# Storing attention rows from SyncE's DMA queue, two units late, in place of GpSimd's queue

## Chip, cores and metric

One core of one Trainium2 chip. The metric is device microseconds of one launch, as the median of several executions.

## What is computed

Three stages in a row, all in fp32 (arrays `x` of 2304 rows by 512):

```python
# attention, B=4, H=8, S=576, DH=64; heads 0-3 masked to a local band, heads 4-7 to a stride of 32
scores = scale * q @ k.T
mask_local   = (rel >= 0) & (rel < 32)
mask_strided = (rel >= 0) & (pos_k % 32 == pos_q % 32)
x = softmax(where(mask, scores, -1e9)) @ v          # rows (b, s), columns (h, d)
# mixture of 8 experts, one expert for each row
e_idx = argmax(x @ w_gate); gate_w = softmax(x @ w_gate)[e_idx]; eom = sigmoid(x @ w_output_gate)
x = gate_w * eom[e_idx] * (relu(x @ w1[e_idx]) @ w2[e_idx])
# gated dense layer
xn = x / sqrt(mean(x * x) + 1e-6) * rms_g
out = (silu(xn @ w_gate2) * (xn @ w_val)) @ w_out
```

## The kernel before

Attention is cut into 14 units for each batch, 56 in all: 6 tiles of 96 query rows for the four local heads, and 8 classes of 72 rows for the four strided heads. The engines run a software pipeline over the units: SyncE issues three loads for a unit (q, k, v), TensorE transposes q and k four units ahead, forms scores two units ahead, transposes the probabilities and weighs the values; VectorE takes the row maxima, copies the transposed probabilities out and normalises into `x_out`, a ring of 7 buffers; ScalarE copies and takes exponentials; GpSimd scales the maxima (`scale_max`) and stores the finished rows to `x_rows` in DRAM. SyncE issues the q and k loads of a unit 10 units ahead of the step it stands at and the loads of v 6 units ahead, each held back by a wait on TensorE that says the input buffer is free. When the rows are in DRAM, SyncE loads them back as 18 tiles `x_g` for the routing: 9 tiles when two batches are stored, 4 after three, 5 after all four. Then come the routing on VectorE, the experts and the dense layer.

Of the kernel before, what the change touches and what calls it, by code (L numbers as in the profile page):

```python
# [27 lines left out]
P = 128  # L28

B, H, S, DH = 4, 8, 576, 64  # L30
HL = H // 2
STRIDE = 32
STEPS = S // STRIDE
QT = 96
TILES = S // QT
CLASSES = 8
CT = S // CLASSES
UNITS = TILES + CLASSES
NU = B * UNITS
QKB = 7  # L40
VB = 7
LEAD = 4
QK_AHEAD = QKB + LEAD - 1
QSB = 4
XO = 7
# [6 lines left out]
D = H * DH  # L52
E, F = 8, 1024
NT = N // P
# [24 lines left out]
def build(nc, q, k, v, w_gate, w_eom, w1, w2, v_gate, v_val, v_out, rms_g, out):  # L79
    ctx = ExitStack()  # L80
    with ctx:
# [27 lines left out]
        c = Region(CONST, ARENA)  # L109
# [57 lines left out]
        x_out = w("x_out", [P, XO, HL * DH])  # L167
# [53 lines left out]
        o = Region(STAGE, WORK - n_t_size * 4)  # L221
# [3 lines left out]
        X = nc.dram_tensor("x_rows", (N, D), FP32).ap()  # L225
# [5 lines left out]
        def sem(name):  # L231
            return ctx.enter_context(nc.semaphore(name))
# [28 lines left out]
        attn_copied = sem("attn_copied")  # L261
        x_stored = [sem(f"x_stored{i}") for i in range(XO)]
# [63 lines left out]
        def unit(j):  # L326

            if j >= TILES:
                return False, j - TILES, CT, CT, mask_stride
            return True, j, QT, P, mask_first if j == 0 else mask_local  # L330


        def v_rows(j):

            return v_local[:, j, :, :] if j < TILES else v_class[:, j - TILES, :, :]


        def class_rows(ap, i):

            return ap.rearrange("o h (i c) d -> c i (o h) d", c=CLASSES)[i]  # L340
# [6 lines left out]
        def key0(t):  # L347
            return max(t * QT - (P - QT), 0)
# [4 lines left out]
        def _(sp):  # L353
            def pinned(ap):

                sp.lower_ap_dma(ap)
                return ap


            def load_qk(b, j, w, wait=True):  # L360
                local, t, nq, _, _ = unit(j)
                if local:
                    rows = [src[b, 0:HL, t * QT:(t + 1) * QT, :].rearrange("o h p d -> p (o h) d") for src in (q, k)]
                else:
                    rows = [class_rows(src[b, HL:H, :, :], t) for src in (q, k)]
                rows = [pinned(src) for src in rows]
                if wait:

                    sp.wait_ge(qkT_ready, w - (QKB - 1))
                for n in range(2):  # L370
                    dst = qk_in[0:nq, j % QKB, n, :].rearrange("p (h d) -> p h d", h=HL)
                    sp.dma_start(dst, rows[n]).then_inc(qk_loaded[j % QKB], 16)

            def load_v(b, j, n, wait=True):
                local, t, _, nk, _ = unit(j)
                if local:
                    rows = v[b, 0:HL, key0(t):key0(t) + P, :].rearrange("o h p d -> p (o h) d")
                else:
                    rows = class_rows(v[b, HL:H, :, :], t)
                rows = pinned(rows)  # L380
                if wait:

                    sp.wait_ge(attn_ready, n - VB + 1)
                sp.dma_start(v_rows(j)[0:nk, :, 0:DH], rows).then_inc(v_loaded[j], 16)
# [16 lines left out]
            ONE = lambda b: slice(b, b + 1) if isinstance(b, int) else bass.ds(b, 1)  # L401


            def early_half(ch, first):

                rows = w1[0:1, ch * D // 2 + first * P:ch * D // 2 + (first + 1) * P, :].rearrange("o p n -> p (o n)")
                n = CH // 2
                sp.dma_start(stage[:, 2 + ch, first * n:(first + 1) * n], rows)\
                  .then_inc(stage_loaded[2 + ch] if first else early_loaded[ch], 16)

            def loads(base_b, n0, j, qk=True, values=True):

                b_of = lambda ahead: base_b((j + ahead) // UNITS)
                if qk:
                    load_qk(b_of(QK_AHEAD), (j + QK_AHEAD) % UNITS, n0 + QK_AHEAD)
                if values:
                    load_v(b_of(VB - 1), (j + VB - 1) % UNITS, n0 + VB - 1)

            for w in range(QKB):
                if w == TILES:  # L420

                    sp.wait_ge(v_zero, 1)
                load_qk(ONE(0), w, w, wait=False)
                load_v(ONE(0), w, w, wait=False)
            for w in range(QKB, QK_AHEAD + 1):
                load_qk(ONE(0), w, w)
            with sp.Fori(0, B - 1) as b:
                for j in range(1, UNITS + 1):
                    loads(lambda o: ONE(b + o), b * UNITS + j, j)
            def load_x(t):  # L430

                sp.dma_start(x_g[t][:, :], X[t * P:(t + 1) * P, :]).then_inc(x_loaded[t], 16)

            def rows_stored(batches):
                for i in range(XO):
                    sp.wait_ge(x_stored[i], 16 * batches * UNITS // XO)

            for j in range(1, UNITS - VB + 1):
                loads(lambda o: ONE(B - 1), (B - 1) * UNITS + j, j, qk=j + QK_AHEAD < UNITS)
                if 2 <= j < 6:  # L440
                    early_half(*divmod(j - 2, 2))
                if j == 6:
                    for n, src in enumerate((w_gate, w_eom)):
                        sp.dma_start(gates[:, :, n * E:(n + 1) * E], src.rearrange("(c p) e -> p c e", p=P))\
                          .then_inc(gates_in, 16)
                    sp.dma_start(g_row[:, :], rms_g.rearrange("(o d) -> o d", o=1).to_broadcast([P, D]))\
                      .then_inc(gates_in, 16)
            for batches, tiles in ((2, range(0, 2 * S // P)), (3, range(2 * S // P, 3 * S // P)),
                                   (B, range(3 * S // P, NT))):
                rows_stored(batches)  # L450
                for t in tiles:
                    load_x(t)
            for ch in range(2, EC):
                expert_chunk(ONE(0), ch, ch, before=ch - 1)

# [29 lines left out]
        def _(pool):  # L485
# [35 lines left out]
            pool.iota(own_no[:, :], [[0, 1]], base=0, channel_multiplier=1,  # L521
                      allow_small_or_imprecise_dtypes=True).then_inc(cst, 1)

            def store(b, j, n):
                local, t, nq, _, _ = unit(j)

                pool.wait_ge(attn_copied, n + 1)
                rows = X.rearrange("(b s) d -> b s d", b=B)[slice(b, b + 1) if isinstance(b, int) else bass.ds(b, 1)]
                if local:
                    dst = rows[:, t * QT:(t + 1) * QT, 0:HL * DH].rearrange("o s d -> (o s) d")  # L530
                else:
                    dst = rows[:, :, HL * DH:D].rearrange("o (i c) d -> c (o i) d", c=CLASSES)[t]
                pool.dma_start(dst, x_out[0:nq, j % XO, :]).then_inc(x_stored[j % XO], 16)  # L533

            def scale_max(j, n):
                _, _, nq, _, _ = unit(j)
                r = j % 2
                pool.wait_ge(raw_max_ready, n + 1)
                if not (isinstance(n, int) and n < 2):

                    pool.wait_ge(probs_ready, n - 1)
                pool.tensor_tensor(neg_max[0:nq, r, :], raw_max[0:nq, r, :], scales[0:nq, :], ALU.mult)\  # L542
                    .then_inc(max_ready, 1)

            def attn_step(b, n, j, more=True):

                if more:
                    scale_max((j + 2) % UNITS, n + 2)
                store(b if j else b - 1, (j - 1) % UNITS, n - 1)

            pool.wait_ge(scales_set, 1)
            scale_max(0, 0)
            scale_max(1, 1)
            scale_max(2, 2)
            with pool.Fori(0, B - 1) as b:
                for j in range(1, UNITS + 1):
                    attn_step(b + j // UNITS, b * UNITS + j, j % UNITS)
            for n in range((B - 1) * UNITS + 1, NU):
                attn_step(B - 1, n, n % UNITS, more=n + 2 < NU)
            store(B - 1, UNITS - 1, NU - 1)  # L560


            def pick_ids(s, ring):
# [89 lines left out]
            with pool.Fori(1, NM) as mm:  # L653
                for t in range(MTT):
                    i, ahead = mm * MTT + t, (t + 1) % MTT
# [10 lines left out]
        def _(act):  # L666
# [5 lines left out]
            def copy_qkT(j, w, first=False):  # L672

                local, t, nq, _, _ = unit(j)
                act.wait_ge(qkT_ready, w + 1)
                if not first:

                    act.wait_ge(scores_ready, w - QSB + 1)
                src = ps[:, j % 2, 0:4 * nq].rearrange("p (c s) -> p c s", c=4)
                dst = qk_local[:, :, t * QT:(t + 1) * QT] if local else qk_class[:, t % QSB, :, :]  # L680
                act.activation(dst, src, ACT.Copy).then_inc(qkT_copied, 1)
# [913 lines left out]
```

## Time and profile before

| what | value |
|---|---|
| median of 3 executions | 969.27 us (968.53 to 971.8) |
| the profiled execution's own time | 970.38 us |
| span of the profiled execution | 968.7 us |
| TensorE busy in the span | 923.4 us (95%) |
| TensorE's share of the chain that ended last | 94% |
| stretch of 50 to 100 us (attention): TensorE, VectorE, ScalarE, GpSimd busy | 48.84, 41.42, 33.62, 18.40 us |
| granted clock and DMA share there | 1.00 and 0.74 |
| 32 + 24 stores of rows by GpSimd | 0.53 us each, first at 17.4, last at 126.2 us; 2.0 to 7.0 us to landing |
| 18 loads of `x_g` by SyncE | first issued at 114.1, last at 131.3 us; 2.7 to 8.0 us to landing |
| transposes of `x_g` on TensorE | 123.1 to 139.8 us |

The span is one execution seen by the hardware profiler. Busy times are sums over an engine's instructions; the instructions by which SyncE issues a DMA do not count as busy and appear on its queue ("SPq") in the timeline. The chain is followed back from the last instruction, at each step to whatever released it.

### The profile page before, as it was taken

What the parts mean: (1) busy time and instruction counts of PE and PEld (TensorE: products, weight loads), DVE (VectorE), ACT (ScalarE), POOL (GpSimd) and SP (SyncE); (2) the same over time, 40 slices, a digit from 0 to 9 for tenths busy, and PEclk for the clock granted to TensorE, in tenths of its full rate; (3) what the DMA queues carried; (4) which work ended last, traced back from release to release, by engine and by line L of the source; (5) the groups of instructions that cost most, each with busy time, mean ns of one, the idle gap of its engine ahead of it and who ended that gap; (6) DMA issues with size and microseconds to landing.
All of it is one profiled execution on the core that took longest, in us unless ns stands there. A gap on an engine that the chain in (4) does not pass through costs nothing.

```text
span 968.7 us, 17081 instructions
## 1 busy us (share of the span) xinstructions
PE 923.4 (95%) x5584; PEld 808.3 (83%) x5585; DVE 448.2 (46%) x757; ACT 329.8 (34%) x771; POOL 244.3 (25%) x298
## 2 busy tenths in 40 slices
PE   9999983999999999999849999999999999999998
PEld 6888862788888888888639999999999999999997
DVE  5888878715616566281037333333333333233222
ACT  5666660444444444444322122112112122211111
POOL 2333342535546566463220000000000000000000
PEclk9999995999999999999969999999999999999999
DMA  7777862815335366162031000000001001000000
GB/s 166 180 179 179 252 241 80 318 53 217 120 134 211 130 217 205 55 209 84 22 119 44 12 23 33 12 22 32 6 16 43 0 22 43 0 0 11 23 1 33
DMA packets 94404, 90.72 MB, mean 94 GB/s; under 512 B 65088, under 2 KB 65536, under 8 KB 94368
## 3 DMA queue, kind: packets, MB, share of 16 engines
q1 hardware_dynamic: 84640, 67.68, 22.8%
q0 software_dynamic: 6128, 16.01, 5.3%
q10 hardware_dynamic: 3600, 6.57, 1.8%
q8 instruction: 21, 0.34, 0.1%
q14 instruction: 15, 0.12, 0.0%
HBM read 74.23 MB, written 16.00 MB: 93 GB/s over the span
## 4 chain that ended last, share of the span: by engine, by line
PE 94%; DVE 2%; ACT 1%; DMA 1%; issue 1%; POOL 0%; ACTq 0%; DVEq 0%; POOLq 0%
PE ps L1524 31%; PE ps L1542 15%; PE ps L1447 15%; PE ps L1431 15%; PE ps L1295 3%; PE ps L1273 3%; PE ps L1283 2%; PE ps L1459 2%; PE ps L1249 2%; PE ps L1407 1%; PE ps L1263 1%; PE ps L1501 1%; PE ps L1339 1%; PE ps L1351 1%; PE ps L1237 1%
## 5 line engine op out<-in xcount | busy, mean ns | idle before, releaser
L1524 PE MATMUL ps<-n_t,arena 128*128 (+1 forms) x1728 | 315.4, 337 | 1.4 <-DVE n_t L1168 1.4
L1524 PEld LDWEIGHTS ps<-n_t,arena 128*128 128x128 f32 x1728 | 305.7, 189 | 8.2 <-DVE n_t L1168 1.8
L1542 PE MATMUL ps<-arena,u_split 128*128 128x512 f32 x648 | 164.0, 397 | 0.9 <-DVE u_split L1181 0.9
L1447 PE MATMUL ps<-arena,h_t 128*128 x600 | 146.8, 399 | 3.7 <-POOL h_t L585 3.7
L1431 PE MATMUL ps<-arena,x_t 128*128 x600 | 146.9, 402 | 3.5 <-issue 1.8
L998 DVE CAST arena<-stage 128x2048 fp32r<-128x2048 f32 x39 | 66.5, 1705 | 171.9 <-PE ps L1447 167.7
L1542 PEld LDWEIGHTS ps<-arena,u_split 128*128 128x128 f32 x648 | 119.7, 188 | 24.2 <-ACT u_split L873 1.3
L1431 PEld LDWEIGHTS ps<-arena,x_t 128*128 128x128 f32 x600 | 113.9, 193 | 27.0 <-issue 4.1
L1447 PEld LDWEIGHTS ps<-arena,h_t 128*128 128x128 f32 x600 | 111.7, 190 | 29.5 <-issue 6.7
L1174 DVE TENSOR_TENSOR act_u<-act_u,ps 128x384 f32<-128x384 f32 x72 | 39.8, 553 | 185.2 <-ACT act_u L862 185.2
L585 POOL TENSOR_TENSOR h_t<-h_raw_t,h_t 128x512 fp32r<-128x512 f32 x50 | 89.3, 1788 | 129.0 <-ACT h_raw_t L798 128.6
L862 ACT ACTIVATE act_u<-ps 128x384 f32<-128x384 f32 x72 | 35.3, 491 | 195.4 <-PE ps L1524 195.3
L1001 DVE TENSOR_TENSOR arena<-stage,arena 128x2048 fp32r<-128x2048 f32 x39 | 100.4, 2575 | 1.3
L636 POOL COPY y_ids<-dest 128x1 uint32 (+1 forms) x19 | 3.4, 183 | 284.2 <-PE ps L1501 281.9
L873 ACT ACTIVATE u_split<-act_u 128x384 fp32r<-128x384 f32 x72 | 37.8, 525 | 98.2 <-DVE act_u L1176 98.2
L1181 DVE TENSOR_TENSOR u_split<-act_u,u_split 128x384 fp32r<-128x384 f32 x72 | 40.2, 559 | 46.4 <-ACT u_split L873 46.4
L691 ACT ACTIVATE probs<-ps,neg_max 72x72 f32<-72x72 f32 (+1 forms) x224 | 56.7, 335 | 1.3 <-POOL neg_max L542 1.3
L806 ACT ACTIVATE ps<-ps 128x512 f32<-128x512 f32 x25 | 14.6, 582 | 115.4 <-PE ps L1447 115.4
L785 ACT ACTIVATE h_raw<-ps 128x512 f32<-128x512 f32 x50 | 30.6, 613 | 59.0 <-PE ps L1431 59.0
L533 POOL DMA_DIRECT2D x_rows<-x_out x56 | 29.6, 529 | 67.1 <-DVE x_out L956 66.1
L1168 DVE TENSOR_TENSOR n_t<-ps,n_t 128x512 fp32r<-128x512 f32 x18 | 12.4, 691 | 63.2 <-ACT n_t L853 63.2
L1176 DVE TENSOR_TENSOR act_u<-act_u,ps 128x384 f32<-128x384 f32 x72 | 39.9, 554 | 2.5
(166 smaller groups left out, 870.6 us busy)
## 6 DMA issues: line engine op xcount, KB each, us to landing
stage<-in_moe_w_dram SPq DMA_DIRECT2D x30, 1024.0 KB, 5.1
y_slots<-y_out ACTq DMA_DIRECT2D x25, 256.5 KB, 2.7
x_g<-x_rows SPq DMA_DIRECT2D x18, 256.0 KB, 5.0
out_dram<-o_buf SPq DMA_DIRECT2D x18, 256.0 KB, 2.0
v_local<-in_v_dram SPq DMA_DIRECT2D x24, 128.0 KB, 3.0
stage<-in_moe_w_gate_dram SPq DMA_DIRECT2D x3, 1024.0 KB, 5.0
stage<-in_moe_w_val_dram SPq DMA_DIRECT2D x3, 1024.0 KB, 5.2
stage<-in_moe_w_out_dram SPq DMA_DIRECT2D x3, 1024.0 KB, 5.7
```

What stands on the lines that cost most here:

```text
L585: pool.tensor_tensor(h_t[:, 1, rows, :], h_raw_t[:, rows, :], h_t[:, 0, rows, :].bitcast(FP32), ALU.subtract).then_inc(h_low, 1)
L691: last = act.activation(probs[0:nq, j % 2, ch, 0:nk], ps[0:nq, 2 + 2 * (j % 2) + ch // 2, at:at + nk], ACT.Exp, bias=neg_max[0:nq, j % 2, ...
L873: act.activation(u_split[:, j % 2, 0, :], act_u[:, j % 2, :], ACT.Copy).then_inc(u_high, 1)
L998: dve.tensor_copy(high, stage[:, place, :]).then_inc(high_ready, 1)
L1001: dve.tensor_tensor(low, stage[:, place, :], high.bitcast(FP32), ALU.subtract)\
L1174: dve.tensor_tensor(act_u[:, r, :], act_u[:, r, :], ps[:, r, 0:MT], ALU.mult).then_inc(gated, 1)
L1176: dve.tensor_tensor(act_u[:, r, :], act_u[:, r, :], ps[:, 2 + r, 0:MT], ALU.mult).then_inc(u_ready, 1)
L1181: dve.tensor_tensor(u_split[:, r, 1, :], act_u[:, r, :], u_split[:, r, 0, :].bitcast(FP32), ALU.subtract).then_inc(u_low, 1)
L1431: last = mm_(ps[:, f, :], x_t[:, pa, cc, :], arena[:, bass.ds(off + col, 512)], start=cc == 0 and n == 0, stop=cc == KD - 1 and n == 2)
L1447: last = mm_(ps[:, 6, :], h_t[:, pa, cc, :], arena[:, bass.ds(off + col, 512)], start=cc == 0 and n == 0, stop=cc == KF - 1 and n == 2)
L1524: last = mm_(ps[:, 2 * n + j % 2, 0:MT], arena[:, col:col + P], rows, start=cc == 0 and i == 0, stop=cc == KD - 1 and i == 2)
L1542: last = mm_(ps[:, 4 + t, :], u_split[:, j % 2, pa, t * P:(t + 1) * P], arena[:, at + pb * CH:at + pb * CH + 512], start=j == 0 and i == 0 ...
```

## The change

GpSimd's `store` goes to SyncE. In the loop over units SyncE issues the loads of unit j and then the store of unit j - 2; GpSimd keeps the scaling of the maxima alone. At the end of attention the stores of the last 7 units stand between the loads of `x_g`.

```diff
@@ -422,11 +422,25 @@
                     sp.wait_ge(v_zero, 1)
                 load_qk(ONE(0), w, w, wait=False)
                 load_v(ONE(0), w, w, wait=False)
+            def store(b, j, n):
+                local, t, nq, _, _ = unit(j)
+                rows = X.rearrange("(b s) d -> b s d", b=B)[b]
+                if local:
+                    dst = rows[:, t * QT:(t + 1) * QT, 0:HL * DH].rearrange("o s d -> (o s) d")
+                else:
+                    dst = rows[:, :, HL * DH:D].rearrange("o (i c) d -> c (o i) d", c=CLASSES)[t]
+                dst = pinned(dst)
+
+                sp.wait_ge(attn_copied, n + 1)
+                sp.dma_start(dst, x_out[0:nq, j % XO, :]).then_inc(x_stored[j % XO], 16)
+
             for w in range(QKB, QK_AHEAD + 1):
                 load_qk(ONE(0), w, w)
+            loads(ONE, 1, 1)
             with sp.Fori(0, B - 1) as b:
-                for j in range(1, UNITS + 1):
+                for j in range(2, UNITS + 2):
                     loads(lambda o: ONE(b + o), b * UNITS + j, j)
+                    store(ONE(b + (j - 2) // UNITS), (j - 2) % UNITS, b * UNITS + j - 2)
             def load_x(t):
 
                 sp.dma_start(x_g[t][:, :], X[t * P:(t + 1) * P, :]).then_inc(x_loaded[t], 16)
@@ -435,9 +449,11 @@
                 for i in range(XO):
                     sp.wait_ge(x_stored[i], 16 * batches * UNITS // XO)
 
-            for j in range(1, UNITS - VB + 1):
-                loads(lambda o: ONE(B - 1), (B - 1) * UNITS + j, j, qk=j + QK_AHEAD < UNITS)
-                if 2 <= j < 6:
+            last = (B - 1) * UNITS
+            for j in range(2, UNITS - VB + 1):
+                loads(lambda o: ONE(B - 1), last + j, j, qk=j + QK_AHEAD < UNITS)
+                store(ONE(B - 1), j - 2, last + j - 2)
+                if j < 6:
                     early_half(*divmod(j - 2, 2))
                 if j == 6:
                     for n, src in enumerate((w_gate, w_eom)):
@@ -445,11 +461,19 @@
                           .then_inc(gates_in, 16)
                     sp.dma_start(g_row[:, :], rms_g.rearrange("(o d) -> o d", o=1).to_broadcast([P, D]))\
                       .then_inc(gates_in, 16)
-            for batches, tiles in ((2, range(0, 2 * S // P)), (3, range(2 * S // P, 3 * S // P)),
-                                   (B, range(3 * S // P, NT))):
-                rows_stored(batches)
-                for t in tiles:
-                    load_x(t)
+            store(ONE(B - 1), UNITS - VB - 1, last + UNITS - VB - 1)
+            rows_stored(2)
+            for t in range(2 * S // P):
+                load_x(t)
+            for j in range(UNITS - VB, UNITS):
+                store(ONE(B - 1), j, last + j)
+                if j == UNITS - 4:
+                    rows_stored(3)
+                    for t in range(2 * S // P, 3 * S // P):
+                        load_x(t)
+            rows_stored(B)
+            for t in range(3 * S // P, NT):
+                load_x(t)
             for ch in range(2, EC):
                 expert_chunk(ONE(0), ch, ch, before=ch - 1)
 
@@ -521,17 +545,6 @@
             pool.iota(own_no[:, :], [[0, 1]], base=0, channel_multiplier=1,
                       allow_small_or_imprecise_dtypes=True).then_inc(cst, 1)
 
-            def store(b, j, n):
-                local, t, nq, _, _ = unit(j)
-
-                pool.wait_ge(attn_copied, n + 1)
-                rows = X.rearrange("(b s) d -> b s d", b=B)[slice(b, b + 1) if isinstance(b, int) else bass.ds(b, 1)]
-                if local:
-                    dst = rows[:, t * QT:(t + 1) * QT, 0:HL * DH].rearrange("o s d -> (o s) d")
-                else:
-                    dst = rows[:, :, HL * DH:D].rearrange("o (i c) d -> c (o i) d", c=CLASSES)[t]
-                pool.dma_start(dst, x_out[0:nq, j % XO, :]).then_inc(x_stored[j % XO], 16)
-
             def scale_max(j, n):
                 _, _, nq, _, _ = unit(j)
                 r = j % 2
@@ -542,22 +555,14 @@
                 pool.tensor_tensor(neg_max[0:nq, r, :], raw_max[0:nq, r, :], scales[0:nq, :], ALU.mult)\
                     .then_inc(max_ready, 1)
 
-            def attn_step(b, n, j, more=True):
-
-                if more:
-                    scale_max((j + 2) % UNITS, n + 2)
-                store(b if j else b - 1, (j - 1) % UNITS, n - 1)
-
             pool.wait_ge(scales_set, 1)
             scale_max(0, 0)
             scale_max(1, 1)
-            scale_max(2, 2)
             with pool.Fori(0, B - 1) as b:
-                for j in range(1, UNITS + 1):
-                    attn_step(b + j // UNITS, b * UNITS + j, j % UNITS)
-            for n in range((B - 1) * UNITS + 1, NU):
-                attn_step(B - 1, n, n % UNITS, more=n + 2 < NU)
-            store(B - 1, UNITS - 1, NU - 1)
+                for j in range(2, UNITS + 2):
+                    scale_max(j % UNITS, b * UNITS + j)
+            for n in range((B - 1) * UNITS + 2, NU):
+                scale_max(n % UNITS, n)
 
 
             def pick_ids(s, ring):
```

## Rows read from the trace of the kernel before

**Rows 1.** Waits by engine, 10 to 130 us: waiter, releaser: us in total, times, longest.
```profile
POOL x_rows L533 <- DVE x_out L956: 66.1, 55, 1.7
...
ACT probs L691 <- POOL neg_max L542: 1.3, 2, 0.8
...
PE ps L1295 <- DVE x_out L956: 1.1, 2, 0.6
```

**Rows 2.** Waits of SyncE's queue, 50 to 100 us, same columns.
```profile
SPq L384 <- PE ps L1295: 9.9, 21, 1.3
```

**Rows 3.** Timeline of SyncE's queue, 10 to 46 us: start, duration, instruction.
```profile
30.08 0.43 SPq L384 DMA_DIRECT2D v_local<-in_v_dram  x1
30.70 0.35 SPq L372 DMA_DIRECT2D qk_in<-in_q_dram  x1
31.15 0.43 SPq L372 DMA_DIRECT2D qk_in<-in_k_dram  x1
31.76 0.39 SPq L384 DMA_DIRECT2D v_local<-in_v_dram  x1
```

## Prediction

> TensorE bounds attention: in the stretch of 50 to 100 us it is busy for 48.84 of 50 us. The change takes the issue of 56 stores, 0.53 us each, from GpSimd and gives them to SyncE. On GpSimd they are not on the path. Most of its time ahead of a store is a wait for finished rows, and the two engines that could feel a late GpSimd barely do: ScalarE waits 1.3 us in all for the scaled maxima, TensorE 1.1 us for normalised rows [rows 1]. So at most about 1 to 2 us can be won there, and I expect less than 1.
>
> What the change adds falls on SyncE, whose queue is nearly full. A unit takes about 2.08 us (some 24 units in 50 us), and in that stretch the queue waits 9.9 us, or 0.41 us a unit [rows 2]; three loads issued back to back take 1.68 us from one unit's v load to the next [rows 3]. A store should cost what a v load does, 0.62 us from its start to the next issue [rows 3]. That sum, 2.3 us, is up to 0.2 us above a unit's period, and 42 units of it make SyncE late by up to 8 us. The q and k loads run six units, about 12 us, ahead of their use and take some 3 us to land, so the lateness should be absorbed, and the last batch, with few q and k loads, lets SyncE catch up before the loads of x_g begin. At the end the last store is issued and lands about when it did. I count +0.7 us in all.
>
> The strongest way to the other side: SyncE's lateness eats the whole lead, TensorE starves late in the third batch, and the last x_g tiles come late too, which costs 5 us and ends at 975 us.
>
> I predict 970.0 us, range 966.5 to 976.0; chances: faster 0.15, within 0.3% 0.52, slower 0.33.

## The result and the profile after

The changed kernel takes 977.12 us (median of 4 executions, 976.2 to 977.88) against 969.66 us before (4 executions): ratio 1.0074, 95% interval 1.0054 to 1.0094. It is slower by 7.5 us, above the range that was given. The profiled execution has a span of 975.3 us against 968.7 us.

Below, lines L384 (load of v) and L372 (loads of q and k) are the same in both kernels; L435 is the new store. The first fence holds the waits of the engines in the kernel after, 10 to 130 us (waiter, releaser: us in total, times, longest), beside [rows 1].

```profile
DVE x_out L961 <- DMA x_rows<-x_out: 2.7, 1, 2.7
...
PE ps L1254 <- DMA qk_in<-in_k_dram: 2.4, 1, 2.4
ACT probs L696 <- POOL neg_max L555: 2.1, 2, 1.6
DVE gates_split L993 <- DMA g_row<-in_moe_rms_g_dram: 1.5, 1, 1.5
...
PE ps L1300 <- DVE x_out L961: 0.5, 1, 0.5
```

GpSimd's 66.1 us of waiting in front of its stores is gone, and with it nothing on the path. New are three waits for transfers, one each: VectorE for the store of a buffer it wants to write again, TensorE for a k load, VectorE for `g_row`. None of them stood in the kernel before.

The waits of SyncE's queue, 50 to 100 us, beside [rows 2]:

```profile
SPq L372 <- PE ps L1254: 1.1, 4, 0.3
SPq L384 <- PE ps L1300: 0.6, 2, 0.3
SPq L435 <- DVE x_out L961: 0.2, 1, 0.2
```

9.9 us of waiting have become 1.9. SyncE is all but full. One unit of it in the timeline of its queue (start, duration, instruction), beside [rows 3]:

```profile
96.50 0.39 SPq L384 DMA_DIRECT2D v_local<-in_v_dram  x1
97.08 0.34 SPq L435 DMA_DIRECT2D x_rows<-x_out  x1
97.62 0.31 SPq L372 DMA_DIRECT2D qk_in<-in_q_dram  x1
98.03 0.42 SPq L372 DMA_DIRECT2D qk_in<-in_k_dram  x1
98.63 0.40 SPq L384 DMA_DIRECT2D v_local<-in_v_dram  x1
```

The store costs 0.54 us from its start to the next issue, and this unit takes 2.13 us. Over the 28 units from the issue of v for unit 14 to that of unit 42, SyncE takes (94.32 - 32.73) / 28 = 2.20 us a unit, while the rest of the kernel finishes a unit every 2.03 us (VectorE's writes of `x_out`, 44.41 to 101.19 us). The starts of some v loads, from the timelines of all kernels of this study:

| v load of unit | before | after | loop's stores back on GpSimd | last batch's stores back on GpSimd | two units in one store | first weights by GpSimd |
|---|---|---|---|---|---|---|
| 14 | 30.08 | 32.73 | 30.84 | 32.86 | 30.78 | 32.46 |
| 28 | 57.85 | 64.69 | 58.57 | 65.00 | 59.62 | 64.24 |
| 42 | 86.26 | 94.32 | 86.99 | 94.59 | 86.66 | 94.02 |
| 55 | 113.43 | 122.50 | 114.57 | 123.58 | 113.77 | 122.44 |
| start of the last `x_out` write (VectorE) | 125.48 | 132.79 | 127.77 | 134.33 | 125.28 | 138.67 |

Until 114 us the lateness costs nothing: VectorE's write of `x_out` for unit 49 starts at 115.03 us before and at 114.79 after. Then it is due all at once. The last k load, that of unit 55, was issued at 104.47 us before; the kernel after issues it at 113.01, and TensorE runs into it. In both kernels it stands behind the first of the half-megabyte loads of weights (L408). Timeline of SyncE's queue before, 100 to 150 us:

```profile
103.58 0.41 SPq L408 DMA_DIRECT2D stage<-in_moe_w_dram  x1
...
104.47 0.43 SPq L372 DMA_DIRECT2D qk_in<-in_k_dram  x1
```

and after, 95 to 150 us:

```profile
112.05 0.43 SPq L408 DMA_DIRECT2D stage<-in_moe_w_dram  x1
...
113.01 0.42 SPq L372 DMA_DIRECT2D qk_in<-in_k_dram  x1
...
113.94 0.40 SPq L435 DMA_DIRECT2D x_rows<-x_out  x1
```

TensorE transposes this load before the change without a wait (its timeline before, 100 to 150 us):

```profile
116.14 0.42 PE L1249 MATMUL ps<-ident,qk_in 72*128 72x72 f32 x4
```

Timeline of TensorE after, 113 to 134 us (what ended the idle time in brackets):

```profile
115.36 0.70 PE L1300 MATMUL ps<-v_class,probs_t 128*72 128x65 f32 x8
118.46 0.74 PE L1254 MATMUL ps<-ident,qk_in 72*128 72x72 f32 x4 [2.40 <-DMA qk_in<-in_k_dram]
...
120.56 1.15 PE L1300 MATMUL ps<-v_class,probs_t 128*72 128x65 f32 x8
```

VectorE stands still at the same time, because the store of the buffer that unit 50 needs (unit 43's) was issued only at 113.94 us; later it waits for `g_row`. Timeline of VectorE, 110 to 150 us:

```profile
119.14 0.42 DVE L961 TENSOR_TENSOR x_out<-ps,rinv 72x256 f32<-72x256 f32 x1 [2.68 <-DMA x_rows<-x_out]
...
126.55 0.20 DVE L993 CAST gates_split<-gates 128x64 fp32r<-128x64 f32 x1 [1.47 <-DMA g_row<-in_moe_rms_g_dram]
```

After the stall TensorE's granted clock falls. Busy times by stretch after (stretch, its length, then PE, PEld, DVE, ACT, POOL busy with counts, granted clock, DMA share, GB/s):

```profile
114.00:116.00 2.00, 2.00 (x32) 1.74 (x30) 1.86 (x6) 1.40 (x6) 0.39 (x2) 1.00 0.95 275
116.00:118.00 2.00, 0.06 (x1) 0.00 (x0) 0.35 (x3) 0.00 (x0) 0.00 (x0) 0.97 0.98 314
118.00:120.00 2.00, 1.54 (x14) 1.29 (x14) 0.42 (x1) 0.76 (x4) 0.00 (x0) 0.50 1.04 302
...
128.00:130.00 2.00, 1.93 (x14) 1.79 (x13) 1.01 (x5) 0.00 (x0) 0.00 (x0) 0.50 0.96 309
130.00:132.00 2.00, 2.00 (x16) 2.00 (x14) 0.30 (x1) 1.31 (x3) 0.00 (x0) 0.61 0.91 320
```

The kernel before keeps a granted clock of 1.00 through all of these stretches. Three of its own:

```profile
106.00:108.00 2.00, 2.00 (x34) 1.82 (x30) 1.83 (x6) 1.49 (x7) 0.73 (x2) 1.00 0.97 300
...
116.00:118.00 2.00, 2.00 (x32) 1.76 (x31) 1.75 (x6) 1.37 (x6) 1.03 (x4) 1.00 1.02 341
118.00:120.00 2.00, 1.93 (x27) 1.51 (x26) 1.72 (x7) 0.94 (x4) 0.94 (x3) 1.00 1.01 304
```

From the chain of what ended last, 108 to 150 us, of the kernel after (start, us, what):

```profile
113.94 5.11 DMA x_rows<-x_out
119.14 0.43 DVE x_out L961
...
120.94 5.59 DMA g_row<-in_moe_rms_g_dram
126.55 0.21 DVE gates_split L993
...
134.57 4.77 DMA x_rows<-x_out
...
142.34 5.44 DMA x_g<-x_rows
147.82 0.66 PE ps L1344 x4
```

Where mostly TensorE's own work filled the chain before, four transfers of about 5 us now stand in it, each issued late by SyncE.

### The profile page after: what moved, and what is told of

It is laid out like the page before. It is cut to its first block, busy times and chain, and to the rows that moved or that the text cites. A ratio compares the mean times of both kernels' runs of the same rounds, so it can differ in the third digit from the quotient of the medians.

```text
span 975.3 us, 17076 instructions
## 1 busy us (share of the span) xinstructions
PE 926.5 (95%) x5584; PEld 811.5 (83%) x5585; DVE 449.4 (46%) x757; ACT 329.8 (34%) x771; POOL 212.9 (22%) x242
## 4 chain that ended last, share of the span: by engine, by line
PE 91%; DMA 3%; DVE 2%; ACT 1%; issue 1%; SPq 1%; POOL 0%; ACTq 0%; DVEq 0%; POOLq 0%
PE ps L1529 31%; PE ps L1547 15%; PE ps L1452 15%; PE ps L1436 14%; PE ps L1300 3%; PE ps L1278 3%; PE ps L1288 2%; PE ps L1464 2%; PE ps L1254 2%; PE ps L1412 1%; DMA x_rows<-x_out 1%; PE ps L1268 1%; PE ps L1506 1%; DMA g_row<-in_moe_rms_g_dram 1%; DMA x_g<-x_rows 1%
## 5 line engine op out<-in xcount | busy, mean ns | idle before, releaser
L1436 PE MATMUL ps<-arena,x_t 128*128 x600 | 144.5, 397 | 3.5 <-issue 1.8
L936 DVE TENSOR_REDUCE raw_max<-ps 72x4 f32<-72x288 f32 (+1 forms) x56 | 31.0, 554 | 15.8 <-PE ps L1278 15.2
```

The lines of the kernel that those rows point to most:

```text
L1436: last = mm_(ps[:, f, :], x_t[:, pa, cc, :], arena[:, bass.ds(off + col, 512)], start=cc == 0 and n == 0, stop=cc == KD - 1 and n == 2)
```

## Experiments

Two theories. Theory 1: the fourth issue a unit makes SyncE late, and the lateness is paid in the last batch. Theory 2: it is the order in the last batch, where the rows stand in one queue with the half-megabyte loads of the first weights and the loads of `x_g`.

### The loop's stores back on GpSimd

GpSimd stores the rows of the first three batches as in the kernel before, SyncE those of the last batch as in the kernel after (with semaphores of its own for each queue).

```diff
-            loads(ONE, 1, 1)
             with sp.Fori(0, B - 1) as b:
-                for j in range(2, UNITS + 2):
+                for j in range(1, UNITS + 1):
                     loads(lambda o: ONE(b + o), b * UNITS + j, j)
-                    store(ONE(b + (j - 2) // UNITS), (j - 2) % UNITS, b * UNITS + j - 2)
...
             with pool.Fori(0, B - 1) as b:
-                for j in range(2, UNITS + 2):
-                    scale_max(j % UNITS, b * UNITS + j)
+                for j in range(1, UNITS + 1):
+                    scale_max((j + 2) % UNITS, b * UNITS + j + 2)
+                    store(b, (j - 1) % UNITS, b * UNITS + j - 1)
...
```

> GpSimd stores the rows of the first three batches again, SyncE those of the last batch, in the changed order. Theory 1 (lateness): with four issues a unit SyncE needs 2.1 to 2.2 us where the engines need 2.04, so it enters the last batch 8 us late, and q, k, x_out and the later loads come late there; without the stores in the loop SyncE enters the last batch on time (its load of v for unit 49 near 101 us, not 109), TensorE does not starve, and the time is 968 to 972 us. Theory 2 (order): it is enough that in the last batch the rows stand in one queue with half-megabyte loads of weights and the loads of x_g; that order is kept, so the time stays at 975 to 978 us.

Measured: 970.01 us, ratio 0.9998 (0.9983 to 1.0014) to the kernel before. v of unit 42 is issued at 86.99 us, 0.7 us later than before, and neither TensorE nor VectorE waits for a transfer at the end of attention. The whole loss is gone with the order in the last batch unchanged, so theory 2 falls. In the profiled execution attention still ends 2.3 us later than before: 0.7 us of it stood there already at unit 49 (115.77 against 115.03 us), and in the rest TensorE's granted clock falls to 0.50 from 124 to 126 us, though no engine waits for a transfer. The median does not show it; this execution, at 971.94 us, was the slowest of ten.

### The last batch's stores back on GpSimd

The other half: SyncE stores in the loop, GpSimd in the last batch, where SyncE's order is that of the kernel before.

```diff
-            last = (B - 1) * UNITS
             for j in range(2, UNITS - VB + 1):
                 loads(lambda o: ONE(B - 1), (B - 1) * UNITS + j, j, qk=j + QK_AHEAD < UNITS)
-                store(ONE(B - 1), j - 2, last + j - 2)
...
-            for n in range((B - 1) * UNITS + 2, NU):
-                scale_max(n % UNITS, n)
+            for n in range((B - 1) * UNITS + 2, NU + 3):
+                if n < NU:
+                    scale_max(n % UNITS, n)
+                if n - 3 >= (B - 1) * UNITS:
+                    store(B - 1, (n - 3) % UNITS, n - 3)
```

> The other half: SyncE stores the rows of the first three batches, GpSimd those of the last. Theory 1 (lateness): SyncE still enters the last batch about 8 us late, so the k load of unit 55 and the load of g_row still come late; only VectorE's wait for x_out goes. 974 to 978 us. Theory 2 (order in the last batch): nothing of the last batch's rows is in SyncE's queue any more, so 968 to 971 us.

Measured: 978.87 us, ratio 1.009 (1.0061 to 1.0119), a little above the forecast 974 to 978. From its waits, 112 to 130 us:

```profile
PE ps L1265 <- DMA qk_in<-in_k_dram: 2.6, 1, 2.6
DVE gates_split L1004 <- DMA g_row<-in_moe_rms_g_dram: 1.9, 1, 1.9
```

VectorE's wait for `x_out` is gone, as forecast, but TensorE's for the k load and VectorE's for `g_row` stay. The lateness from the loop is enough for the whole loss; the wait for the row buffer is not needed for it.

### Two units' rows in one store

All rows still go through SyncE's queue at the changed places, but the rows of two neighbouring units go out by one instruction: 8 issues a batch, not 14, and the same bytes.

```diff
             def store(b, j, n):
+                if j % XO in (0, 2, 4):
+                    return
+                two = 1 if j % XO == XO - 1 else 2
...
-                sp.dma_start(dst, x_out[0:nq, j % XO, :]).then_inc(x_stored[j % XO], 16)
+                at = j % XO + 1 - two
+                sp.dma_start(dst, x_out[0:nq, at:at + two, :]).then_inc(x_stored[at], 16)
```

> All rows still go through SyncE's queue at the changed places, but two units' rows by one instruction (8 issues in place of 14 for a batch, the same bytes). Theory 1 (lateness by the number of issues): SyncE needs about 1.57 + 8/14 * 0.55 = 1.9 us a unit, under 2.04, keeps up, and the time is 968 to 973 us. Theory 2 (order and bytes in one queue): bytes and order are the same, so 975 to 978 us.

Measured: 970.82 us, ratio 1.0004 (0.9988 to 1.0019). Waits of its SyncE queue, 50 to 100 us:

```profile
SPq L384 <- PE ps L1305: 2.3, 7, 0.7
SPq L440 <- DVE x_out L966: 1.1, 4, 0.4
SPq L372 <- PE ps L1259: 0.5, 3, 0.2
```

SyncE waits 3.9 us again and so is no longer full, and it enters the last batch 0.4 us late instead of 8.1. With the stores in the same queue and with the same bytes, the loss follows the number of issues.

### The first weights by GpSimd

As after, but GpSimd issues the four half-megabyte loads of the first expert's weights, the two gate loads and `g_row`, first at 103.3 and last at 113.1 us, nearly when the kernel before issued them (103.58 and 112.87 us).

```diff
-                if j < 6:
-                    early_half(*divmod(j - 2, 2))
-                if j == 6:
...
             for n in range((B - 1) * UNITS + 2, NU):
                 scale_max(n % UNITS, n)
+                j = n - 2 - (B - 1) * UNITS
+                if 2 <= j < 6:
+                    early_half(*divmod(j - 2, 2))
+                if j == 6:
...
```

> As changed, but the four half-megabyte loads of weights, the two of the gates and that of g_row are issued by GpSimd, so they no longer stand ahead of SyncE's q, k and stores in its queue, nor take its time. SyncE is still 8 us late at the start of the last batch. Theory 1 (lateness): the lead of the loads is used up, but a load then lands about 3 us after its issue and no longer 5.4, just in time; most of the stall at 116 us goes, and x_g is still a few us late: 971 to 975 us. If lateness alone did it, whatever stands ahead in the queue, the time stays at 976 to 978 us. Theory 2 (order): 968 to 971 us.

Measured: 981.0 us, ratio 1.0115 (1.0082 to 1.0148), slower than all three forecasts. From its timelines of SyncE's queue (108 to 150 us) and of TensorE (110 to 118 us):

```profile
112.97 3.16 SPq L372 DMA_DIRECT2D qk_in<-in_k_dram  x1
116.17 0.47 SPq L384 DMA_DIRECT2D v_class<-in_v_dram  x1
```

```profile
113.67 0.44 PE L1286 MATMUL ps<-ident,probs 72*72 72x72 f32 x4
117.64 0.59 PE L1298 MATMUL ps<-v_class,probs_t 128*72 128x65 f32 x3 [3.53 <-DVE x_out L959]
```

The weights come on time and SyncE's own transfers late, so they meet: the DMA engines are full (share 1.01 from 110 to 115 us), SyncE hangs in one issue for 3.16 us, and VectorE waits 5.2 us in two waits for stores of rows. TensorE's 3.53 us come from the longest of these waits: by the chain that ended last, the store in question was issued at 109.16 us and took 7.82 us to land. Taking the weights out of SyncE's queue alone did not help its own transfers; but the run also moved the weights to an earlier time, so how much of a landing time is the queue and how much the shared engines is not shown.

## Why the prediction was wrong

The forecast was 970.0 us (966.5 to 976.0), 0.7 us above the kernel before; 977.12 us were measured, 7.5 above it.

**The main cause.** SyncE has too many DMAs to issue. With a store beside the three loads of each unit (one of the 56 pieces of attention) its queue needs 2.20 us a unit where the kernel finishes one every 2.03. Its waits, the slack that was left in it, have fallen from 9.9 to 1.9 us in the stretch of 50 to 100 us, and by unit 42 it is 94.32 - 86.26 = 8.1 us later than before. That is paid at the end of attention: the last k load is issued at 113.01 us and not at 104.47, TensorE wants it at 116.1 and gets it at 118.5, and attention ends 7.3 us later. When only the stores of the looped three batches went back to GpSimd, the kernel took 970.0 us (ratio 0.9998); when only those of the last batch did, 978.9 us. With all stores on SyncE but two units in one instruction, the same bytes by 8 issues a batch in place of 14, it took 970.8 us (ratio 1.0004).

**Right: nothing was to be won at GpSimd.** The stores there were not on the path, and the loop ran at the same pace without them: VectorE's write of unit 49 starts at 115.03 us before and 114.79 after.

**Right: the term for SyncE.** It was forecast that four issues take up to 2.3 us and that SyncE falls up to 8 us behind over the loop. Measured: 2.20 us a unit and 8.1 us. Two sizes behind it were a little high, 2.30 against 2.20 us for the four issues and 2.08 against 2.03 us for a unit; that their difference came out at some 0.2 us all the same is in part luck. The Trainium skill says in "DMA: Bandwidth & Descriptors", section "Issuing engines are not separate DMA queues", that issuing from several engines saves only the time a sequencer takes to start a DMA, and calls that time usually small relative to the DMA itself. That it saves this time agrees with the runs: with the stores of the first three batches back on GpSimd the loss was gone. A store's 0.54 us is small, too, beside the 2.5 us that GpSimd's stores of 96 KB took to land (median, 10 to 150 us before), and yet on a queue that was nearly full it made the whole loss.

**Wrong: that the lateness is absorbed.** This is the step that failed. The loads were said to run 12 us ahead of their use and to land in some 3 us, which would have left 9 us for a lateness of 8. The lead before was 11.7 us (issue at 104.47, transposed at 116.14). Of it 3.0 us remained, and the load took 5.4 us to land and not 3. It stands among the half-megabyte loads of weights: the DMA engines' share is 0.95 to 1.04 there (114 to 120 us), against 0.62 to 0.71 in the loop (stretches of 10 and 20 us from 10 to 110 us). The 3 us were a landing time from the loop, and the load that decides is in the last batch, where the kernel before already had a share of 0.97 to 1.01 (106 to 112 us) behind the same load. That the full DMA engines made the landing long is likely, but no run shows it apart from the order in the queue. So TensorE stood for 2.4 us, and VectorE at the same time for 2.7 us, waiting for the store of a row buffer, and later 1.5 us for `g_row`.

**Wrong: that SyncE catches up in the last batch.** It was said to have few q and k loads there, and the last store was to go out and land about when it did. Before the loads of `x_g` SyncE has seven stores more and the same weights to issue; it is 9.1 us late at its last v load (122.50 against 113.43), and the last store goes out at 134.57 us and not at 126.20.

**Left out: what a stall of TensorE costs behind it.** From 116 to 118 us TensorE is busy for 0.06 us; from 118 to 130 the granted clock is 0.50, the lower level of 1.2 GHz, and eight matmuls that took 0.70 us take 1.15. Between VectorE's writes for units 49 and 55 the kernel before needs 10.45 us and the kernel after 18.00: 2.6 us of the difference are the stall itself (119.14 - 114.79 against 1.71), 1.5 the wait for `g_row`, and about 3.4 remain for the slower clock and smaller waits. The stall is not the only thing after which the clock fell there: with the stores of the first three batches back on GpSimd it was 0.50 from 124 to 126 us without a wait for a transfer, TensorE having been busy for 1.41 of 2 us from 120 to 122 and again from 122 to 124 us, while the kernel before, about as busy (1.36 and 1.49 us), kept 1.00. The prediction's opposite case, TensorE starving and `x_g` late, was the right mechanism, though it put the starving in the third batch and it came in the fourth. It was priced at 975 us, 2 us too low, and had no term for the clock; that it came so close is in part luck, since the clock also gave time back further on.

**The sum.** Attention ends 7.3 us later (125.48 to 132.79 us), the routing's end slips by 1.0 more (the last store takes 4.77 us to land, the last `x_g` load 5.44), so the first expert's matmuls start at 172.16 us and not at 163.86. There 2.4 us come back, because the clock happens to be higher: the first two groups of 24 matmuls take 7.49 and 5.76 us against 8.36 and 7.32 (granted clock over the second: 1.00 against 0.72). At the last expert's end the clock takes 1.2 us again, a group of 24 matmuls from 483.84 us taking 8.56 us against 7.34 from 478.61. Together that is 7.1 us; the spans differ by 6.6 us and the medians by 7.5, and where the remaining half microsecond goes was not followed.

## What to carry to other kernels

Count the issues of a DMA queue like the work of an engine: the sum from one issue to the next against the period of the loop, with the waits that are left as the measure of slack. Here a queue that was 8% too slow (2.20 us against 2.03) showed nothing for a hundred microseconds while the lead of its loads was eaten, and then several transfers were late at once. The lead must be judged with the landing time at the place where it runs out, not with that of the loop. Before moving DMAs to a queue, see whether they can be made fewer.

## What was not expected

Giving loads away from the late queue made things worse: with the weights and gates issued by GpSimd on time and all else as changed, the kernel took 981.0 us. In its profile the late q, k, v and rows meet them on full DMA engines (share 1.01): one store took 7.82 us to land, VectorE stood for it, and a single issue on SyncE took 3.16 us in place of 0.4. So an issue is not of fixed length. That full engines make it longer is not shown: the kernel before had one of 1.48 us in the loop (from 71.53 us, DMA share 0.46 from 71 to 73 us) and none above 0.66 us from 106 to 112.8 us, where the share was 0.97 and more. The Trainium skill names a solid track of the issuing sequencer as one form of being bound by DMAs ("Perfetto Trace Analysis", section "What 'DMA-bound' means"). Here the track is not solid in the loop, with 0.1 to 0.2 us between issues, and the queue is too slow all the same; the sign was its waits, which fell from 9.9 us to 1.9 us in 50 us.
